# Twelve rounds of a recurrence: another order of the work on three engines, and products of different array blocks issued alternately

## The edit

The key and query tiles are stored with the two halves of the partitions swapped. Gram, query, predict and state products therefore read the other half of the rows than that of the columns they write, and the state is kept in swapped halves too (`advance` writes the half opposite to delta's); solve, delta and the joining products stay within one half. `read_out` is split in a state part and a delta part. TensorE's round gets another order, and four places issue two kinds of product alternately, head by head: state with delta, query with the level-16 right product, solve with advance, and delta with advance. VectorE and ScalarE get new orders, with the two halves `p` of error and delta apart. For chunks from 3 on, the Gram and query products of half `p` share bank `p`, where Gram products had bank 0 and query products bank 1. GpSimd clears the inverse tile and the row tiles, which ScalarE did, and SyncE issues its transfers in another order in the first nine rounds.

```diff
+        def gram_bank(n, p):
+            return bank[3] if n == 0 and p == 1 else bank[0] if n < 3 else bank[p]
+
+        def query_bank(n, p):
+            return bank[1] if n < 3 else bank[p]
+
...
-            for c in range(NC):
+            for c in range(NC - 3):
+                blocks_written(c + 3, 0, NU)
+                inverse_written(c + 2)
+                if c and c + 4 < NC:
+                    load_k(c + 4, 0)
+                if c and c + 4 < NC:
+                    load_k(c + 4, 1)
+                blocks_out(c + 3)
+                if c == 2:
+                    sp.wait_ge(cleared, 2)
+                front_rows(c - 2)
+                if c == 1:
+                    load_padding()
+                blocks_in(c + 2)
+                if c + 4 < NC:
+                    load_q(c + 4, 0)
+                if c + 4 < NC:
+                    load_q(c + 4, 1)
+            for c in range(NC - 3, NC):
...
+            def inverse_cleared(c):
+                pool.wait_ge(f_mm, 2 * c + 2)
+                pool.memset(Y[:, c % NY], 0.0).then_inc(y_clear, 1)
+
+            def sums_cleared(c):
+                for t in range(3 * (c - 1), min(3 * c, NT + 1)):
+                    pool.memset(y_all[:, t], 0.0).then_inc(y_zero, 1)
...
-            pool.wait_ge(p_ok, 1)
             for c in range(NC):
+                if c >= 2:
+                    rows_out(c - 2)
+                if c + NY < NC:
+                    inverse_cleared(c)
+                if c == 0:
+                    pool.wait_ge(p_ok, 1)
                 shares_taken(c)
-                if c >= 2:
-                    pool.wait_ge(read_mm, 2 * c + 1)
-                    rows_out(c - 2)
+                if c >= 1:
+                    sums_cleared(c)
...
+            def keys(n, a, which, h):
+                return kq_sb[half_rows(CH - a, key_rows(n)), n % NKQ, which, h]
+
+            def gram_ready(n, p):
+                pe.wait_ge(k_in[n % NKQ], loads_of(n))
+                if n >= 3:
+                    pe.wait_ge(r_ok, 2 * n)
+                    pe.wait_ge(pt_ok, 2 * n - 1 + p)
+                elif n:
+                    pe.wait_ge(r_ok, 2 * n + p)
+
+            def gram_head(n, h):
+                for a in HALVES:
+                    k = keys(n, a, 0, h)
+                    last = mul(gram_bank(n, h // NH)[half_rows(a), CH * (h % NH):CH * (h % NH) + CH], k, k)
+                return last
 
             def gram_product(n, p):
-                pe.wait_ge(k_in[n % NKQ], loads_of(n))
-                if n:
-                    pe.wait_ge(r_ok, 2 * n + p)
+                gram_ready(n, p)
                 for h in heads(p):
-                    for a in HALVES:
-                        k = kq_sb[half_rows(a, key_rows(n)), n % NKQ, 0, h]
-                        last = mul(gram_bank(n, p)[half_rows(a), CH * (h % NH):CH * (h % NH) + CH], k, k)
+                    last = gram_head(n, h)
                 last.then_inc(r_mm, 1)
...
+            def query_ready(n, p):
+                pe.wait_ge(q_in[n % NKQ], loads_of(n))
+                if n >= 3:
+                    pe.wait_ge(r_ok, 2 * n + p + 1)
+                elif n or p:
+                    pe.wait_ge(pt_ok, 2 * n + p)
+
+            def query_head(n, h):
+                for a in HALVES:
+                    last = mul(query_bank(n, h // NH)[half_rows(a), CH * (h % NH):CH * (h % NH) + CH], keys(n, a, 0, h), keys(n, a, 1, h))
+                return last
+
             def query_product(n, p):
-                pe.wait_ge(q_in[n % NKQ], loads_of(n))
-                if n or p:
-                    pe.wait_ge(pt_ok, 2 * n + p)
+                query_ready(n, p)
                 for h in heads(p):
-                    for a in HALVES:
-                        kq_h = kq_sb[half_rows(a, key_rows(n)), n % NKQ, :, h]
-                        last = mul(bank[1][half_rows(a), CH * (h % NH):CH * (h % NH) + CH], kq_h[:, 0], kq_h[:, 1])
+                    last = query_head(n, h)
                 last.then_inc(p_mm, 1)
...
+            def right16_heads(n, g):
+                for a in HALVES:
+                    last = mul(level_out(a, g), Z16[half_rows(a), g], solved16(Y[half_rows(a), n % NY], g))
+                return last
...
-            def predict(c, p):
-                pe.wait_ge(s_ok, 2 * c + p - 1)
-                for h in heads(p):
-                    for a in HALVES:
-                        last = mul(small(3 + p, a, h), kq_sb[half_rows(a), c % NKQ, 0, h], columns(state[:, c % 2], a, h))
-                last.then_inc(e_mm, 1)
-
-            def solve(c, p):
+            def predict_head(c, h):
+                for a in HALVES:
+                    last = mul(small(3 + h // NH, a, h), keys(c, a, 0, h), columns(state[:, c % 2], CH - a, h))
+                return last
+
+            def advance_head(c, h):
+                for a in HALVES:
+                    last = mul(small(3 + h // NH, CH - a, h), kt_sb[half_rows(a), c % NKT, D * h:D * h + CH], columns(delta, a, h))
+                return last
+
+            def solve_head(c, h):
+                for a in HALVES:
+                    e = columns(vt_sb[:, 0] if c == 0 else err, a, h)
+                    last = mul(small(3 + h // NH, a, h), Y[half_rows(a), c % NY, h], e)
+                return last
...
+            def state_ready(c, p):
+                pe.wait_ge(s_ok, 2 * c + p - 1)
+                pe.wait_ge(xt_ok, 2 * c + p - 1)
+
+            def state_head(c, h):
+                for a in HALVES:
+                    last = pe.matmul(small(5 + h // NH, a, h), keys(c, a, 1, h), columns(state[:, c % 2], CH - a, h),
+                                     start=(h % NH == 0), stop=False, skip_group_check=True)
+                return last
+
+            def delta_head(c, h):
+                for a in HALVES:
+                    last = pe.matmul(small(5 + h // NH, a, h), PT[half_rows(a), c % NPT, h], columns(delta, a, h),
+                                     start=(c == 0), stop=True, skip_group_check=True)
+                return last
+
+            def delta_ready(c, p):
                 pe.wait_ge(pt_ok, 2 * c + p + 1)
                 pe.wait_ge(delta_ok, 2 * c + p + 1)
                 if c >= 1:
-                    pe.wait_ge(xt_ok, 2 * c + p - 1)
-                for h in heads(p):
+                    pe.wait_ge(state_read, 2 * c + p - 1)
+
...
+            def state1_with_delta0(c):
+                if c >= 1:
+                    state_ready(c, 1)
+                delta_ready(c, 0)
+                for i in range(NH):
                     if c >= 1:
-                        for a in HALVES:
-                            pe.matmul(small(5 + p, a, h), kq_sb[half_rows(a), c % NKQ, 1, h],
-                                      columns(state[:, c % 2], a, h), start=True, stop=False)
-                    for a in HALVES:
-                        last = pe.matmul(small(5 + p, a, h), PT[half_rows(a), c % NPT, h], columns(delta, a, h),
-                                         start=(c == 0), stop=True)
-                last.then_inc(read_mm, 1)
+                        a = state_head(c, NH * 1 + i)
+                    b = delta_head(c, NH * 0 + i)
+                if c >= 1:
+                    a.then_inc(state_read, 1)
+                b.then_inc(read_mm, 1)
+
+            def query1_with_right16(c):
+                if c + 3 < NC:
+                    query_ready(c + 3, 1)
+                if c + 1 < NC:
+                    pe.wait_ge(z16_ok, c + 2)
+                for i in range(NH):
+                    if c + 3 < NC:
+                        a = query_head(c + 3, NH * 1 + i)
+                    if c + 1 < NC:
+                        b = right16_heads(c + 1, i)
+                if c + 3 < NC:
+                    a.then_inc(p_mm, 1)
+                if c + 1 < NC:
+                    b.then_inc(y16_mm, 1)
+
+            def solve1_with_advance0(c):
+                solve_ready(c, 1)
+                if c + 1 < NC:
+                    pe.wait_ge(delta_ok, 2 * c + 0 + 1)
+                for i in range(NH):
+                    a = solve_head(c, NH * 1 + i)
+                    if c + 1 < NC:
+                        b = advance_head(c, NH * 0 + i)
+                a.then_inc(f_mm, 1)
+                if c + 1 < NC:
+                    b.then_inc(s_mm, 1)
...
+            def delta1_with_advance1(c):
+                delta_ready(c, 1)
+                if c + 1 < NC:
+                    pe.wait_ge(delta_ok, 2 * c + 1 + 1)
+                for i in range(NH):
+                    a = delta_head(c, NH * 1 + i)
+                    if c + 1 < NC:
+                        b = advance_head(c, NH * 1 + i)
+                a.then_inc(read_mm, 1)
+                if c + 1 < NC:
+                    b.then_inc(s_mm, 1)
...
-                ahead, onward = c + 3 < NC, c + 1 < NC
+                predict0(c)
+                gram0(c)
                 if c >= 1:
-                    predict(c, 0)
```

(236 more changed lines are left out.)

61 lines of the change are left out of this document (29 added, 32 removed).

## The program it belongs to

```python
def _attn_ref(q, k, v, beta):
    B, H, S, D = q.shape                      # 4, 8, 768, 48
    k_n = k / (np.linalg.norm(k, axis=-1, keepdims=True) + 1e-06)
    state = np.zeros((B, H, D, D), dtype=np.float32)
    for t in range(S):
        kt, vt, bt = (k_n[:, :, t], v[:, :, t], beta[:, :, t, None])
        y[:, :, t] = np.einsum('bhd,bhde->bhe', q[:, :, t], state)
        v_old = np.einsum('bhde,bhd->bhe', state, kt)
        state = state + bt[:, :, :, None] * np.einsum('bhd,bhe->bhde', kt, vt - v_old)
    return y
...
x = y, as 3072 tokens x 384
x = _moe_ref(x, ...)       # 8 experts, each token goes to the one of its largest logit
return _moe2_ref(x, ...)   # 4 experts, every token through all, weighted by domain_probs
```

## The kernel as it stood

| what | value |
|---|---|
| time, median of 3 runs | 1404.79 us (1400.71 to 1406.83) |
| span of the profiled execution | 1404.9 us |
| TensorE matmul busy, whole span | 1344.5 us (96%) |
| VectorE busy, whole span | 1017.4 us (72%) |
| ScalarE busy, whole span | 368.6 us (26%) |
| GpSimd busy, whole span | 379.0 us (27%) |
| gate transposes (L919) in the chain of waits begin at | 98.73, 122.92, 144.08, 167.81, 190.28, 210.83, 232.06, 251.08, 270.07, 291.37 us |
| mean granted TensorE clock | 0.985 of full speed |

### Its profile

The page is one execution under the profiler, slowest core; times in us unless marked ns, Lnnn a source line. Parts: engine busy times, 40 slices in busy tenths (PEclk is TensorE's granted clock), DMA queues, the critical chain, the costliest instruction groups (busy, mean ns, idle before and its releaser), DMA issues.

```text
span 1404.9 us, 34313 instructions
## 1 busy us (share of the span) xinstructions
PE 1344.5 (96%) x12765; PEld 1234.7 (88%) x12766; DVE 1017.4 (72%) x1936; ACT 368.6 (26%) x883; POOL 379.0 (27%) x460
## 2 busy tenths in 40 slices
PE   7889899889999999999999999999999999999996
PEld 7779788888899899987999999999999999999996
DVE  5678787656656666678877777777777777777775
ACT  3557677530111111122121111111121111211110
POOL 1001011115444440575122221213131313131325
PEclk8999999989999999999999999999999999999998
DMA  6655454445333321100000000000000000000003
GB/s 156 134 113 135 107 139 109 121 138 183 111 121 107 108 74 63 41 12 12 23 12 22 11 22 11 23 11 22 11 22 11 22 11 22 11 22 12 11 18 117
DMA packets 101968, 85.55 MB, mean 61 GB/s; under 512 B 57521, under 2 KB 93489, under 8 KB 101873
## 3 DMA queue, kind: packets, MB, share of 16 engines
q1 hardware_dynamic: 78336, 44.62, 12.7%
q10 hardware_dynamic: 20464, 29.89, 6.7%
q0 software_dynamic: 3072, 9.71, 1.9%
HBM read 68.01 MB, written 16.18 MB: 60 GB/s over the span
## 4 chain that ended last, share of the span: by engine, by line
PE 88%; DVE 4%; issue 3%; ACT 2%; POOL 1%; DMA 1%; SPq 0%; ACTq 0%; POOLq 0%; DVEq 0%
PE bank L1022 23%; PE bank L1024 23%; PE bank L1023 23%; PE bank L785 12%; PE bank L1058 2%; PE bank L908 1%; PE bank L911 1%; ACT R L1229 1%; POOL out_dram L779 1%; PE bank L1029 1%; PE bank L919 1%; DVE sums L1909 1%; DVE x_mixed L1896 0%; DMA kt_sb<-in_kt_dram 0%; ACTq L1237 0%
## 5 line engine op out<-in xcount | busy, mean ns | idle before, releaser
L1924 DVE SCALAR_TENSOR_TENSOR y_all<-bank,aux_all,y_all 128x384 f32<-128x384 f32 x360 | 218.0, 616 | 102.4 <-PE bank L1024 100.1
L1464 ACT ACTIVATE gTh<-sums 128x512 fp32r<-128x512 f32 x192 | 110.9, 624 | 614.3 <-PE bank L1024 610.5
L1909 DVE TENSOR_TENSOR sums<-bank,sums 128x512 f32<-128x512 f32 x336 | 223.7, 688 | 59.2 <-PE bank L1024 45.8
L1022 PE MATMUL bank<-v2h,gTh 128*128 128x384 f32 x768 | 257.2, 335 | 1.4 <-DVE y_all L1924 0.7
L1024 PE MATMUL bank<-v2h,gTl 128*128 128x384 f32 x768 | 257.2, 335 | 0.0
L1023 PE MATMUL bank<-v2l,gTh 128*128 128x384 f32 x768 | 256.9, 334 | 0.0
L662 POOL TENSOR_TENSOR w_split_sb<-w_raw,w_split_sb 128x384 fp32r<-128x384 f32 (+1 forms) x98 | 110.3, 1170 | 156.4 <-ACT w_split_sb L1418 142.3
L1022 PEld LDWEIGHTS bank<-v2h,gTh 128*128 128x128 f32 x768 | 144.2, 188 | 3.9 <-DVE y_all L1924 1.0
L1023 PEld LDWEIGHTS bank<-v2l,gTh 128*128 128x128 f32 x768 | 144.2, 188 | 1.8
L1024 PEld LDWEIGHTS bank<-v2h,gTl 128*128 128x128 f32 x768 | 144.1, 188 | 0.0
L1913 DVE SCALAR_TENSOR_TENSOR gTl<-sums,gTh 128x512 fp32r<-128x512 f32 x192 | 139.4, 767 | 4.9 <-ACT gTh L1464 1.6
(11 more groups left out here) (239 smaller groups left out, 2668.0 us busy)
## 6 DMA issues: line engine op xcount, KB each, us to landing
w_raw<-in_moe_w_dram ACTq DMA_DIRECT2D x13, 1536.0 KB, 6.9
xs_in<-x_rows SPq DMA_DIRECT2D x31, 203.0 KB, 2.4
v_raw<-in_moe_w_dram SPq DMA_DIRECT2D x15, 384.0 KB, 3.1
kq_sb<-in_kq_dram SPq DMA_DIRECT2D x28, 192.0 KB, 3.7
vt_sb<-in_vt_dram ACTq DMA_DIRECT2D x20, 192.0 KB
vA_raw<-in_moe_w_dram SPq DMA_DIRECT2D x15, 256.0 KB, 2.6
kq_sb<-in_kq_dram SPq DMA_DIRECT2D x14, 256.0 KB, 6.0
x_rows<-zeros SPq DMA_DIRECT2D x15, 203.0 KB, 4.0
```

What stands on the lines that cost most here:

```text
L1022: pe.matmul(dst, lh, rh, start=first, stop=False)
L1464: act.activation(sum_place(gTh, k), sums[:, SUM_TILE[k]], ACT.Relu).then_inc(g_hi, 1)
L1909: dve.tensor_tensor(out_, x, y, ALU.add).then_inc(sum_ok, 1)
L1924: dve.scalar_tensor_tensor(out=a, in0=src, scalar=share, in1=a, op0=ALU.mult, op1=ALU.add).then_inc(acc_ok, 1)
```

## Forecast, written ahead of the run

TensorE would fall to 16.8 us a round, so VectorE becomes the limit: 16.7 us of work plus 2.5 us waits, 19.3 to 19.5 us, 2 us less in each of ten rounds, 20 us; 1385 us, between 1364 and 1404 us.

## Measured

| kernel | time, median | lowest to highest |
|---|---|---|
| before | 1402.75 us, 4 runs beside the changed kernel | 1400.52 to 1406.83 us |
| changed | 1430.05 us, 4 runs | 1426.34 to 1434.17 us |

The account below looks back on a forecast made before the run.

Parts of the forecast that it names:

- The gain that was forecast: Recurrence: rounds of 19.3 to 19.5 us, 2 us less in each of ten full rounds, 20 us in all.
- Crossed products issued side by side with others run at twice the rate: TensorE, four stretches of 64 instructions mixing same-half and crossed products: half the time, from about 30 ns each.
- TensorE therefore saves 3.8 us a round: TensorE in the recurrence: 256 of about 600 instructions a round at half the time save about 3.8 us.
- The transfers' new order was counted for nothing: SyncE's transfers: the forecast's sum has no term for their new order.
- VectorE becomes the limit, with 16.7 us of work and 2.5 us of waits: Recurrence: VectorE's unchanged 16.7 us plus waits for inverse blocks and its own products make 19.3 to 19.5 us a round.
- The level-32 right product behind the left one costs 0.9 us a round: TensorE: standing straight behind the left product, it waits for ScalarE's copy of 0.585 us; about 0.9 us lost a round.
- Ten full rounds gain and the rest stays: Each of ten full rounds gets 2 us shorter; the expert stages, some 1,100 us, stay.
- Clearing moved to GpSimd counts for nothing: ScalarE's clearing, 1.05 us and three times 0.51 us per round, leaves an engine that is not the limit: no gain.
- The named way to the other side: Crossed products gain nothing; copy wait and VectorE's order add 1 us a round: 1415 us; 0.13 for slower by over 0.5%.

## Afterwards

### Why the prediction was wrong

The prediction was 1385 us, range 1364 to 1404 us; the kernel took 1430 us, 27 us more than before. The main cause of the loss is the new order of SyncE's transfers together with the new orders on TensorE and VectorE: with the key and query loads moved to the head of SyncE's round, and nothing else changed, 14 of the 27 us came back. The gain that was forecast did not come because faster products on TensorE mostly turned into stops for its own instructions. Step by step:

**Crossed products issued side by side with others run at twice the rate: right, as long as instructions are at hand.** 144 product instructions, most of them alternated, took 2.00 us, 14 ns each, against about 30 ns before. TensorE's busy time for seven rounds fell from 140.1 to 122.7 us, 2.5 us a round, where 3.8 us were forecast.

**TensorE therefore saves 3.8 us a round: wrong as kernel time.** This is the step at which the gain failed. TensorE's instructions arrive in blocks of 256, which is 128 products of this size, and a new block of products came every 3.47 us at best in the run that measured it. There, 768 products alternately crossed and uncrossed, waiting for nothing, ran in bursts of 128 with stops of 1.07 to 1.95 us between most of them, 29 ns a product in the mean, no faster than uncrossed ones. In the old order, with and without crossing, TensorE's busy time fell by 21.0 us over seven rounds, its stops without any cause in the program rose from 4.2 to 17.6 us, and the rounds together became 6.8 us shorter. Those stops ended 2.4 to 3.1 us after a transfer of instructions had begun, all 18 of them that lasted 0.4 us or more. A round has about 600 products, so the blocks in it take at least 4.7 times 3.47 us, 16.3 us (an estimate), but a stretch at 14 ns a product outruns the supply long before that. Crossing was worth 7 us of the whole kernel in the old order (1400.3 against 1407.2 us). In the new order it was worth 5 us, with intervals that overlap, where 38 us were counted on TensorE and 20 us for the kernel.

**The transfers' new order was counted for nothing: wrong, and the largest single cause of the loss.** In the changed kernel the load of the next queries stands in SyncE's queue behind the inverse blocks, these wait for VectorE's block solving, this now waits for the level-16 product, and that stands behind the query product on TensorE: a loop of 22.5 us, longer than the old round of 21.4 us. TensorE waited 24.2 us for these loads. With key and query loads first in SyncE's round and nothing else changed, the kernel took 1418.1 us, 1.0% of the time or 14 us less by the ratios, and in its trace the tenth round began at 250.5 us, where the changed kernel has 265.0 us and the kernel before 251.1 us. The same SyncE order put alone into the kernel before cost nothing (ratio 0.9998): it is the combination with the new orders on VectorE and TensorE that closes the loop.

**VectorE becomes the limit, with 16.7 us of work and 2.5 us of waits: the wait was mis-sized.** Its work was right: 114.1 to 118.0 us in seven rounds, 16.3 to 16.9 us each. Its waits in the changed kernel were 36.0 us over seven rounds (19.9 for the level-16 product, 9.5 for delta's, 4.2 for Gram blocks, 2.4 for the state's), 5.1 us a round. The 2.5 us were too low even for the kernel before, whose waits of VectorE add up to 25.4 us in seven rounds (11.0 for the inverse blocks, 14.4 for TensorE), 3.6 us each, and the new order adds a wait in the middle of the block solving. No run shows VectorE alone as the limit; with the loads first, TensorE was still the busier of the two (124.7 against 118.0 us in seven rounds).

**The level-32 right product behind the left one costs 0.9 us a round: right in kind and nearly in size.** TensorE stopped there for 0.7 us in each round (4.7 us in seven). With that product moved behind delta and advance the time fell by 4.7 us (1412.1 to 1407.5 us, with intervals that just overlap), about 0.4 us a round.

**Ten full rounds gain and the rest stays: wrong.** The last three rounds took 53.2 us before and 67.0 us after. There the new order has ScalarE round the first expert's weights (2.75 us) ahead of the level-32 copy that TensorE waits for, and the inverse blocks go out behind a read-out that now ends the round. With these two mended the last stretch became 5.4 us shorter in the trace. TensorE, often idle there, ran at a granted clock of 0.80 against 0.95.

**Clearing moved to GpSimd counts for nothing: right.** Clearing, banks and alternation without crossing, in the old order, gave a ratio of 1.0016 (0.9997 to 1.0036).

**The named way to the other side was crossed products that gain nothing from their neighbours, with the copy wait and VectorE's stricter order adding 1 us a round, for 1415 us.** The double rate did come, though not in the mean of a long run of such products. The copy wait came, and VectorE's order had a part in the loop. The order of the loads, the supply of instructions and the last rounds were not named.

The account of the 27 us by the ratios: 14 us come back with the loads first, 3 us (6 us by the medians) with the last rounds mended, 4 us with the level-32 product moved; 5 us stay. In the trace of that last kernel the last three rounds take 57.6 us against 53.2, while the rounds ahead of them are about as fast as before; what costs in those three is not shown. In full rounds the stops for instructions and the lower clock stay as well: in one round the clock stood at 0.50 from 198 to about 208 us after a stop of 1.97 us. Filler products raised the clock from 0.91 to 0.96 and left the time within 0.12%, so the clock's own share stays open.

### What to carry to other kernels

When the order on several in-order engines changes, follow each load's place in its queue back through what stands ahead of it, round by round: a load that waits behind a result of its own consumer's successors closes a loop, and the loop's length is the round's, whatever the engines save. Side-by-side products in different blocks of the array double TensorE's rate only as long as instructions are at hand; with products of 64 columns, count the product instructions per round times 27 ns (3.47 us for 128, the best that was measured) to 29 ns (the mean) as a floor. To set the fast stretches apart did not avoid the stops: they came to 17.6 us in seven rounds, and to 19.6 us with the fast stretches close together. Take the waits of the limiting engine from the new order, not from the old trace.

### What the runs showed of the hardware

- Four 64x64 blocks of the array work side by side: 64-column product instructions at 14 to 16 ns (144 in 2.00 us, 128 in 2.10 us) instead of 29 to 30 ns.
- TensorE's stream of instructions has a rate of its own: bursts of 128 products, 3.47 to 4.04 us from one to the next with the transfer engines at 0.01 to 0.03 of their time, so 27 to 32 ns a product. 2048 more products in the program were 16 more packets of 16 KB on the queue of instructions. Uncrossed products of 64 columns run at just about this rate, and the old order without crossing showed only small stops (4.2 us in seven rounds). The kernel before had 11.2 us of them, but its two longest (2.6 and 2.9 us) ended 5.0 and 6.5 us after the last such packet had begun, so they do not fit that pattern, and their cause is open.
- After stops of 2 to 3 us the granted clock stood at 0.50 to 0.52 in stretches behind (198 to 208 us of one round, 232 to 234 us of another), and 30 product instructions then took 1.87 us, where 32 of the same kind take 1.15 us at full clock. In the run of products by themselves, where nothing else stopped TensorE, the clock stood at 1.00 in the first bursts and at 0.69 from 345 to 350 us, where the fourth of the stops of 1.37 to 1.95 us had just ended. Whether the stops alone bring the clock down is not shown.
